# The first steps of a fused attention: key loads on a second queue, sink values in four transfers, sixteen identity transposes

### What is the reference?

```python
# attention: q, k, v are (2, 8, 768, 64) fp32; n_sink = 4, window = 128
scores = scale * np.matmul(q, k.transpose(0, 1, 3, 2))
keep = (pos[None, :] < n_sink) | ((rel >= 0) & (rel < window))   # rel = query - key position
a = softmax(np.where(keep, scores, -1e9)); attn = np.matmul(a, v)
# MLP 1: (1536, 512) x (512, 2048), rational gate, x (2048, 512)
h = x @ w_in
g = (a0 + a1*h + a2*h**2 + a3*h**3) / (1 + abs(b0)*abs(h) + abs(b1)*h**2 + 1e-6)
x = g @ w_out
# MLP 2: the same sizes
h = x @ w_in2
out = (h * sigmoid(1.702 * h)) @ w_out2
```

### What was edited?

The first unit's key transfers move from SyncE's queue to ScalarE's, the first pair of them before ScalarE's table load. The sink values come by four transfers on SyncE's queue (one for each sink row, broadcast to 32 partitions) in place of 24 on the two queues, and VectorE no longer zeroes their tile. The reduction that makes pick moves on VectorE from ahead of the first step into step 2, and what VectorE waits for ahead of the first step is the masks alone. TensorE transposes the identity ten times ahead of the first transposes of queries and keys and six times behind them, into a bank that is not in use then.

```diff
-    v_sinks = v.rearrange("b h s d -> s (b h) d")[0:SINK]
+    v_sinks = [v.rearrange("b h s d -> s (b h) d")[i:i + 1] for i in range(SINK)]
...
-        CONSTS = 14
+        MASKS = 12
+        CONSTS = MASKS + 2
...
-        def load_sinks(eng, j):
-
-            for i in range(2 * TERMS):
-                row = j * STEP_ROWS + i * SINK
-                eng.dma_start(v_snk[row:row + SINK, :, :, :].rearrange("p u h d -> p (u h) d"), v_sinks).then_inc(v_snk_loaded, 16)
...
             for c in range(3):
-                load_qk(0, c)
+                for h in range(2):
+                    sp.dma_start(q_nat[:, 2 * c:2 * c + 2, h, :], q_h[h, :, 2 * c:2 * c + 2, :]).then_inc(qk_loaded[c], 16)
             load_v(0)
+            for i in range(SINK):
+                sp.dma_start(v_snk[i:P:SINK, :, :, :].rearrange("p u h d -> p (u h) d"),
+                             v_sinks[i].to_broadcast([P // SINK, 2 * UNITS, D])).then_inc(v_snk_loaded, 16)
...
             reload_qk(1, 1)
-            sp.wait_ge(snk_zeros, 1)
-            for j in range(2):
-                load_sinks(sp, j)
             reload_qk(1, 2)
...
+            def keep_busy(times):
+
+                for _ in range(times):
+                    pe.transpose(PT_bank[1][:, 0:P], ident[:, :], ident[:, :])
+
             pe.wait_ge(ident_ready, 1)
+            keep_busy(10)
             transpose_qk(0, 0)
+            keep_busy(6)
...
-                act.wait_ge(v_snk_loaded, 16 * (NQ - 2) * 2 * TERMS)
+                act.wait_ge(v_snk_loaded, 16 * SINK)
...
+            def load_first_k(c):
+                for h in range(2):
+                    act.dma_start(k_nat[:, 2 * c:2 * c + 2, h, :], k_h[h, :, 2 * c:2 * c + 2, :]).then_inc(qk_loaded[c], 16)
+
+            load_first_k(0)
             sc.preload_act_table_set("natural_log_exp_and_others")
-            act.wait_ge(snk_zeros, 1)
-            for j in range(2, NQ - 2):
-                load_sinks(act, j)
+            load_first_k(1)
+            load_first_k(2)
             qk_high(0, 0)
...
+            def pick_cases():
+                dve.wait_ge(cases_cut, 2)
+                ve.tensor_reduce(pick[:, :], cases[:, :, :, :, :].rearrange("p w j c h -> p w (j c h)"), mybir.AxisListType.X,
+                                 ALU.add).then_inc(pick_ready, 1)
...
-            ve.memset(v_snk[:, :, :, :], 0.0).then_inc(snk_zeros, 1)
             ve.memset(v_ex[:, :, :, :].bitcast(F32), 0.0).then_inc(vx_zeros, 1)
             qk_low(0, 0)
             qk_sinks_low(0)
-            dve.wait_ge(consts, CONSTS)
-            dve.wait_ge(cases_cut, 2)
-            ve.tensor_reduce(pick[:, :], cases[:, :, :, :, :].rearrange("p w j c h -> p w (j c h)"), mybir.AxisListType.X, ALU.add).then_inc(pick_ready, 1)
+            dve.wait_ge(consts, MASKS)
...
+                    if u == 0 and n == 2:
+                        pick_cases()
```

More of the change, by code:

```diff
@@ L144, in attention_and_two_mlps @@
         consts = sem("consts")
-        snk_zeros = sem("snk_zeros")
         pad_zeros = sem("pad_zeros")
```

### What did one profiled run look like?

How to read it: one execution, slowest core, us unless ns; L and a number is a source line. 1 busy time by engine, 2 the same in 40 slices (tenths; PEclk the granted TensorE clock), 3 DMA queues, 4 the chain that set the end, 5 groups by cost and what they waited for, 6 DMA issues and landing times.

```text
span 667.2 us, 9393 instructions
## 1 busy us (share of the span) xinstructions
PE 648.9 (97%) x3240; PEld 532.9 (80%) x3240; DVE 407.3 (61%) x860; ACT 365.6 (55%) x732; POOL 154.2 (23%) x246
## 2 busy tenths in 40 slices
PE   5899999999999999999999999999999999999998
PEld 4688888878888788888788888888888888878886
DVE  6788988688888988888988863222232222222222
ACT  4798898788886666667888874111111111111112
POOL 5468666544440000000244443000000000000000
PEclk9799999999999999999999999999999999999999
DMA  5733353132221000000122230000010000000001
GB/s 121 177 84 72 90 113 102 33 95 95 95 95 32 0 1 1 0 1 0 33 94 96 95 101 26 0 1 1 0 64 0 1 1 0 32 32 1 0 1 63
DMA packets 64046, 30.88 MB, mean 46 GB/s; under 512 B 41856, under 2 KB 58240, under 8 KB 64000
## 3 DMA queue, kind: packets, MB, share of 16 engines
q1 hardware_dynamic: 63184, 30.10, 16.0%
q10 hardware_dynamic: 816, 0.20, 0.1%
HBM read 26.61 MB, written 3.15 MB: 45 GB/s over the span
## 4 chain that ended last, share of the span: by engine, by line
PE 84%; DVE 6%; ACT 3%; issue 3%; POOL 2%; SPq 1%; DMA 1%; ACTq 1%; DVEq 0%; POOLq 0%
PE bank L443 27%; PE bank L445 26%; PE bank L444 26%; PE bank L494 1%; POOL probs L397 1%; DVE probs L853 1%; DVE PT L838 1%; PE bank L456 1%; PE bank L495 1%; DVE X L982 1%; ACTq L221 1%; POOL v_pad L412 1%; SPq L221 1%; DMA out_dram<-den 1%; SPq L267 1%
## 5 line engine op out<-in xcount | busy, mean ns | idle before, releaser
L443 PE MATMUL bank<-X,W 128*128 128x512 f32 x384 | 151.0, 393 | 0.0
L445 PE MATMUL bank<-X,W 128*128 128x512 f32 x384 | 150.7, 392 | 0.0
L444 PE MATMUL bank<-X,W 128*128 128x512 f32 x384 | 149.9, 390 | 0.0
L956 DVE TENSOR_TENSOR bank<-vm,bank 128x512 f32<-128x512 f32 x48 | 33.4, 696 | 185.8 <-ACT vm L761 185.8
L761 ACT ACTIVATE vm<-bank 128x512 f32<-128x512 f32 x48 | 28.9, 601 | 204.1 <-PE bank L445 204.1
L386 POOL TENSOR_TENSOR W<-stage,W 128x512 fp32r<-128x512 f32 x64 | 81.7, 1298 | 211.4 <-ACT W L641 211.4
L444 PEld LDWEIGHTS bank<-X,W 128*128 128x128 f32 x384 | 72.2, 188 | 16.6
L445 PEld LDWEIGHTS bank<-X,W 128*128 128x128 f32 x384 | 72.0, 188 | 16.5
L443 PEld LDWEIGHTS bank<-X,W 128*128 128x128 f32 x384 | 72.1, 188 | 15.9
L443 PE MATMUL bank<-G,W 128*128 128x512 f32 x192 | 76.0, 396 | 2.0 <-DVE G L920 1.1
L443 PE MATMUL bank<-W,G 128*128 128x512 f32 x192 | 76.1, 397 | 1.0 <-DVE den L964 1.0
(11 more groups left out here) (103 smaller groups left out, 1190.4 us busy)
## 6 DMA issues: line engine op xcount, KB each, us to landing
stage<-in_moe_w_in_dram SPq DMA_DIRECT2D x32, 256.0 KB, 2.7
stage<-in_moe_w_out_dram SPq DMA_DIRECT2D x32, 256.0 KB, 3.0
q_nat<-in_q_dram SPq DMA_DIRECT2D x48, 64.0 KB, 2.2
k_nat<-in_k_dram SPq DMA_DIRECT2D x48, 64.0 KB, 2.1
v_nat<-in_v_dram SPq DMA_DIRECT2D x16, 192.0 KB, 3.2
out_dram<-h SPq DMA_DIRECT2D x5, 256.0 KB, 2.1
out_dram<-den SPq DMA_DIRECT2D x5, 256.0 KB, 2.2
v_ex<-v_sp SPq DMA_DIRECT2D x4, 128.0 KB, 3.9
```

Source lines behind the costliest of these rows:

```text
L443: pe.matmul(o, wh, mh, start=start, stop=False, skip_group_check=skip)
L444: pe.matmul(o, wh, ml, start=False, stop=False, skip_group_check=skip)
L445: return pe.matmul(o, wl, mh, start=False, stop=stop, skip_group_check=skip)
L956: ve.tensor_tensor(gate_bank[f % 2][:, :], vm[:, f % 2, :], h_bank[f % 2][:, :], ALU.mult).then_inc(g_ready, 1)
```

### What were the times without the change?

| | before |
|---|---|
| median of three runs | 669.58 us |
| the profiled execution, its own time | 669.33 us |
| its span | 667.2 us |
| TensorE matmul busy (PE) | 648.9 us, 97% |
| TensorE weight load (PEld) | 532.9 us |
| VectorE (DVE) | 407.3 us, 61% |
| ScalarE (ACT) | 365.6 us, 55% |
| GpSimd (POOL) | 154.2 us, 23% |
| mean granted TensorE clock | 0.995 |
| chain of waits that ended last | PE 84%, DVE 6%, ACT 3%, issue 3% |

### Faster or slower?

Change in run time: -0.43%.

| | before | after |
|---|---|---|
| median | 669.34 us | 666.52 us |
| lowest to highest (11 runs each) | 668.74 to 669.85 us | 664.84 to 668.51 us |
| the profiled execution, its own time | 669.33 us | 666.23 us |
| its span | 667.2 us | 664.0 us |

The ratio is 0.9957, 95% interval 0.9945 to 0.9969: the change takes 2.8 us off. The forecast was 665.7 us.

The account below looks back on a forecast made before the run. The prediction took TensorE to bound the kernel at the far end, so early savings should reach the end almost whole. Its terms, 1.65 + 0.4 + 0.7 + 1.1 = 3.85 us, gave 665.7 us, range 662.8 to 668.0.

Parts of the forecast that it names:

- The first block: At the kernel's start: last key transfer about 1.0 us sooner, ScalarE free at about 5.0 us for its copy; 1.65 us less.
- The sinks: ScalarE's 1.98 us wait for sink values at 19.63 us ends, TensorE's next wait on VectorE stays; worth 0.4 us.
- The early rise of the clock: Sixteen identity transposes from about 1.6 us fill TensorE's waits and raise its clock earlier; saves perhaps 0.7 us.
- the second fall of the clock: Granted clock of 0.50 in 23 to 29 us, costing about 2.3 us; half a chance shorter waits avoid it: 1.1 us.
- the named way to the other side: TensorE, faster early, waits longer for VectorE; clock at 0.50 some 8 us more, costing 4 us, ending at about 671 us.

### Why was the prediction right, and where it was not?

The main cause. The kernel went from 669.3 to 666.5 us because TensorE's work in the first 20 us began sooner and ran at the higher clock, and because the sink values, which had held the later steps to a fixed time whatever went on ahead of them, came sooner. Before, ScalarE could not start its copies of the sink values ahead of 19.63 us, when the last of them landed. The number that shows it: with all of the change in place but the four sink transfers issued late, so that they landed at 19.4 us again, the kernel took 669.4 us, and ScalarE waited 4.65 us for them. SyncE issues one transfer after the other, at about 0.5 us each for keys and queries, so what stands late on its queue comes late however fast the rest is. No part does it alone: the sixteen identity transposes alone gave 669.5 us, the sink part alone 670.6, sink part and keys' own queue without the identity transposes 668.4, and sink part and identity transposes without the keys' own queue 670.6. The keys' own queue alone was not run.

- *The first block: keys sooner and ScalarE free sooner, 1.65 us.* Nearly right. At the second set of query and key transposes the changed kernel led by 1.59 us, but some of that is the clock's: in two executions without an early rise of the clock (one with no identity transposes, one with them) it was 1.22 and 1.46 us. The keys gave 0.69 (not 1.0: the first transposes began at 4.10 us and not at about 3.8), and ScalarE free of its twelve sink issues the rest.
- *The sinks, 0.4 us.* This step failed. It priced the wait for the sink values by itself, as 0.3 us seen behind VectorE plus a little, less the moved reduction. But with only the sink part the kernel took 670.6 us, 1.1 us more than before (by the traces 0.6 us lies behind the last matmul, where the last output transfer took 2.7 us to land instead of 2.2); and with the sink values late the rest brings nothing (669.4 us). A wait that ends with a transfer is not worth its length; it is a floor, and it takes away whatever is gained ahead of it. The step also missed two costs. VectorE's two sink operations, now beside GpSimd's work, take 2.17 us and not 1.41, and a tiny one behind them 0.90 and not 0.17; with GpSimd's work moved away they took 1.65 us and the tiny one 0.16. The Trainium skill, page "GPSIMD Engine Reference", section 1, Specifications, says that GpSimd shares its SBUF interfaces with VectorE, with contention where a VectorE instruction has two SBUF inputs; the sink operation has two, and the trace agrees (GpSimd's pair of scalings took 1.81 us there and 0.95 elsewhere). And with four more transfers ahead of the reloads on one queue, the reload of unit 1's keys became the floor: TensorE waited 0.5 us for it with the sink part alone and 2.0 us with the identity transposes beside it. The keys' own queue takes that away.
- *The early rise of the clock, 0.7 us.* The mechanism was right, the size too small. TensorE went from 0.42 to 0.27 us for a transpose at 4.6 us, and between the second set of transposes and the first one of unit 1 (the second pair of heads) the lead grew from 1.59 to 2.82 us, 1.2 us. By the medians the sixteen transposes are worth 1.9 us in the changed kernel (668.4 us without them). Without the keys' own queue they brought nothing (670.6 us with and without): there the clock rose in the trace, the kernel led by 1.9 us, and the wait for the reload took it. In the kernel before they brought nothing either (669.5), but in its trace the clock had not risen before 28 us.
- *Half a chance of 1.1 us for avoiding the second fall of the clock.* It was not avoided. The granted clock fell at 11.5 us, while TensorE, twice as fast, waited 0.9 us for VectorE, and stayed at 1.2 GHz for 13.7 us, where this fall had lasted 6.8 us before. That was the named way to the other side (some 8 us more at 0.50, 4 us of cost); it cost less, because the clock was back at 25.2 us and not at 29.6, so that the lead went from 2.36 to 3.21 us there. With 31 more identity transposes in TensorE's waits the clock stayed up to 22.3 us and the kernel took 664.0 us; of these 2.5 us at most 1.1 are the clock's, by the two traces, and 1.4 a stop of TensorE in the MLPs that this one trace lacks.

In the profiled execution the parts come to 1.59 (up to the second set of transposes) + 1.23 (early clock) - 0.36 (sink step) - 0.10 + 0.85 (sooner end of the fall) = 3.21 us, the lead at 33 us; the median of all executions is 2.8. The forecast sum was 3.85 us. That the total is near it is in part luck: the early clock gave more than its term and the fall was not avoided, while the sink term, far too small as the removal of a floor, had its missed costs beside it.

### What carries over to other kernels?

When an engine waits for a transfer that was issued late, look at what is gained ahead of it and whether that ends at the transfer: make such a queue shorter first, and only then speed up what lies ahead. Undoing each part alone is not enough where the parts gate each other; a part that costs 1.1 us alone (here the sinks) can be the one without which the rest brings nothing. After a change that makes TensorE faster in a stage that VectorE or ScalarE also bound, look at its new waits and at the granted clock behind them. And before a difference of two kernels is put down to one stage, compare them stage by stage up to the end: 1.4 of the 2.5 us that the additional identity transposes seemed to bring lay at 490 us.

### What did the runs show of the hardware?

The profile's view of the granted clock says 1.00 from the start of every trace, while the transposes take 0.42 us, the same as where it says 0.50, and 0.27 where it says 1.00 later. Ahead of its first change the view is not to be trusted; the duration of one known matmul is.

Identity transposes don't raise the clock early in every execution. In the profiled one of the changed kernel it rose at 4.7 us. In that of the same kernel with its sink transfers in the middle of the reloads (ScalarE waits for them in neither), TensorE did the same work in the first 6 us and still took 0.45 us at 6.85 us:

```profile
4.97 1.48 PE L536 MATMUL bank<-ident 128*128 128x128 f32 x6
6.85 0.45 PE L451 MATMUL bank<-ident,q_nat 128*128 128x128 f32 x1 [0.40 <-DVE qk_t L832]
```

There it rose at 17.2 us, and this execution took 668.17 us, as long as a kernel with no identity transposes (668.4). The Trainium skill, page "TensorE: Matmul & The Clock Gate", section "What's actually happening", says that the moment of the rise varies by half a microsecond either way; here two executions differed by 12.5 us.

The changed kernel's eleven executions fit this. Each has its time and its mean granted clock on record, which tells how long the falls lasted (0.989 with the 13.7 us of the profiled one, 0.995 with 6.8 us). Five had 0.987 to 0.989 and took 666.2 to 667.5 us. One had 0.992 and took 665.3. Five had 0.995: three of them took 664.8 to 665.1 us, as if the clock had risen early and fallen for 6.8 us only, and two 668.1 and 668.5, like the execution with the late rise. So the longer fall would cost about 2 us, and the spread of the changed kernel (664.8 to 668.5 us, where the kernel before had 668.7 to 669.9) would be that of its clock. No trace shows it for the ten that were not profiled; the pair of traces with and without the 31 additional transposes puts the price at 1.1 us at most, and whether the three fastest executions also lacked TensorE's stop in the MLPs stays open.

The first transfers took longer on two queues than on one: the keys' median from issue to landing was 2.8 us on ScalarE's queue where SyncE's were 2.4 before, with the transfer engines at 1.12 of their share in 4 to 6 us (0.68 before). The Trainium skill, page "DMA: Bandwidth & Descriptors", section "Issuing engines are not separate DMA queues", says that a second issuing engine saves only the time to initiate a transfer, which is usually small beside the transfer. The trace agrees with the first half: nothing landed faster, and what was saved is six issues of about 0.5 us on SyncE's queue. With them back on it the kernel took 670.6 us instead of 666.5.
